# Sliding-window attention in half-units of 64-query tiles, in front of a routed MLP

## What was changed

A unit is now worked in two halves, one per head (plain) or per pair of residues (dilated). A plain half-unit is nine 64-query tiles of 96 keys, a dilated one twelve tiles of 48 queries (computed as 64) of 80 keys. K is stored once. Score tiles contract over the 64 rows of one half and write 64 output rows, so each uses a quarter of the array; the halves alternate, and then the column groups. A half-unit's scores fill one bank with 480 columns on 128 partitions, so softmax has 8 passes per batch instead of 14. P is transposed in up to six tiles of 128 rows into two banks: ScalarE copies out the first three tiles, VectorE the rest. The product with V takes 64 stationary columns, in alternating column groups. V is loaded with an overlap of 32 rows for each 64 (plain) or 48 (dilated) rows. The masks are built from two smaller parts, and the stores of the result follow the new tiling.

```diff
-        vn = [... [KP, NQ, 2, D + 1] if u < 2 else [K1, 2, 2, DIL, D + 1] ...]
-        KT = [[at(WORK, f"KT{i}{half_}", [P, WINDOW + S], f32) for half_ in range(2)] for i in range(2)]
+        vn = [... [PK, PTILES, 2, D + 1] if u < 2 else [DK, DPARTS, 2, DIL, D + 1] ...]
+        KT = [at(WORK, f"KT{i}", [P, WINDOW + S], f32) for i in range(2)]
...
+PQ, PK, PTILES = 64, 64 + WINDOW, S // 64
+PBLK = (PTILES + 1) // 2
+DQ, DK, DPARTS = 48, 48 + WINDOW, 3
+DBLK = 2 * DPARTS
+SW = 480
+PT_A = 3
...
+            def scores(b, u):
...
+                for h in range(2):
+                    pe.matmul(bank[h][:, 0:SW].rearrange("p (t c) -> p t c", t=nt), ident16, (m_plain if u < 2 else m_dil)[:, :, :],
+                              start=True, stop=False)
...
+                    tiles = [(t % 2, t // 2, PQ * t) for t in range(PTILES)]
...
+                    tiles = [(c, DPARTS * hh + a, HALF * hh + CL * c + DQ * a) for hh in range(2) for a in range(DPARTS) for c in range(2)]
+                for i, (g, j, at_) in enumerate(tiles):
+                    for h in range(2):
+                        rows = slice(D * h, D * h + D)
+                        last[h] = pe.matmul(bank[h][PQ * g:PQ * g + PQ, j * nk:(j + 1) * nk], QT[u % 2][rows, at_:at_ + PQ],
+                                            KT[u % 2][rows, at_:at_ + nk], start=False, stop=(i >= len(tiles) - 2))
...
+            def transposed(b, m):
...
+                for part, bk, ev in ((range(PT_A), 2, pt_a), (range(PT_A, nt), 3, pt_b)):
+                    if not (isinstance(b, int) and b * HU + m == 0):
+                        pe.wait_ge(ev, b * HU + m)
+                    for i, j in enumerate(part):
+                        rows = PQ if u < 2 and j == PBLK - 1 else P
+                        last = pe.transpose(bank[bk][0:nk, i * P:i * P + rows], pr[0:rows, j * nk:(j + 1) * nk], ident[0:rows, 0:rows])
+                    last.then_inc(t_done, 1)
...
+            def values(b, m):
...
+                for j in range(nt):
+                    for g in range(2):
+                        if u < 2:
+                            t = min(2 * j + g, PTILES - 1)
+                            c0, vt = PQ * t, vn[u][:, t, h, :]
+                        else:
+                            c0, vt = P * j + PQ * g, vn[u][:, j % DPARTS, j // DPARTS, 2 * g + h, :]
+                        last = pe.matmul(bank[4 + h][PQ * g:PQ * g + PQ, j * (D + 1):(j + 1) * (D + 1)], PT[h][0:nk, c0:c0 + PQ], vt,
+                                         start=True, stop=True)
...
             def batch(b, behind, last=False):
...
+                for u in range(4):
...
+                    scores(b, u)
+                    for it in groups[0]:
                         item(b, it, rings)
+                    if lag:
+                        transposed(b, 2 * u - 2)
+                    for it in groups[1]:
+                        item(b, it, rings)
+                    if lag:
+                        transposed(b, 2 * u - 1)
+                    for it in groups[2]:
+                        item(b, it, rings)
+                    if lag:
+                        values(b, 2 * u - 2)
+                        values(b, 2 * u - 1)
...
+            def pt_rest(b, m):   # VectorE
...
+                nc.vector.tensor_copy(PT[h][0:nk, PT_A * P:PT_A * P + w], bank[3][0:nk, 0:w]).then_inc(pt_b, 1)
```

More of the change, by code:

```diff
@@ L37 @@
 MASKED = -1e30
-QP, KP = 96, 128
+QP = 96
 NQ = S // QP
@@ L81, with groups_of @@
 FIRST_ROWS = -(-TG // (SR + 1)) + 1
-def pair_of(s):
-    return max(u for u in range(4) if FIRST_QUAD[u] <= s)
 def is_q(item):
     return item[0] == "q"
-def items_of(n, first, last):
-    return [it for it in STEP_ITEMS[n] if not (first and it[0] in "dl") and not (last and it[0] == "q" and it[1] >= UNITS)]
+def groups_of(u, first, last):
+    q = [] if last and u == 3 else [("q", 4 * (u + 1) + j) for j in range(4)]
+    x = [it for it in STEP_X[u] if not (first and it[0] in "dl")]
+    return q[0:2], q[2:3] + x[0:1], x[1:] + q[3:]
 def ring(first, last):
-    seq = [it for n in range(QUADS) for it in items_of(n, first, last)]
+    seq = [it for u in range(4) for group in groups_of(u, first, last) for it in group]
     out = {}
@@ L102, in ring @@
         number = it[1] if is_q(it) else sum(1 for o in seq[:k] if not is_q(o))
-        back = seq[k - 2] if k >= 2 else ("q", 2 + k)
+        back = seq[k - 2] if k >= 2 else ("q", 2 + k) if first or k else ("x",)
         out[it] = (k % 2, number, back)
@@ L147, in build @@
         win_raw = at(IN_SPLIT, "win_raw", [P, KD, F2], f32, 32 * KB)
-        xo_p = at(STAGE, "xo_p", [QP, NQ, 4, D], f32)
-        xo_d = at(STAGE, "xo_d", [QD, 2, DIL, 4, D], f32)
+        xo_p = at(STAGE, "xo_p", [P, PBLK, 4, D], f32)
+        xo_d = at(STAGE, "xo_d", [P, DPARTS, 2, 4, D], f32)
+        probs = [[at(STAGE, f"probs{i}{h}", [P, SW], f32) for h in range(2)] for i in range(2)]
+        PT = [at(STAGE, f"PT{i}", [PK, DBLK * P], f32) for i in range(2)]
+        assert cursor[STAGE] <= STAGE + 32 * KB
         raw1 = at(STAGE, "raw1", [P, KD, F1], f32, 0)
@@ L196, in build @@
         MASKS = MISC + 512
[L197 to L203, removed]
+        ident16 = at(MASKS, "ident16", [P, P], bf16)
+        m_plain = at(MASKS, "m_plain", [P, PBLK, PK], bf16)
+        m_dil = at(MASKS, "m_dil", [P, DBLK, DK], bf16)
+        mx = [at(MASKS, f"mx{i}", [P, DBLK], f32) for i in range(2)]
+        rec = [at(MASKS, f"rec{i}", [P, DBLK], f32) for i in range(2)]
+        den = [at(MASKS, f"den{i}", [P, DBLK], f32) for i in range(2)]
         R = cursor[MASKS]
@@ L374, in build, with blocks, parts_of @@
         y_bank = [bank[0], bank[1], bank[7]]
[L376 to L383, removed]
+        def blocks(u):
+            return (PBLK, PK) if u < 2 else (DBLK, DK)
+        def parts_of(u):
+            return (P + PQ if u < 2 else PT_A * P), blocks(u)[1]
         @block.sync
         def _(sp):
-            qv = [a.rearrange("b h (i p) d -> b h p i d", p=QP) for a in (q, k, v)]
+            qv = [a.rearrange("b h (i p) d -> b h p i d", p=QP) for a in (q, k)]
             qd = [a.rearrange("b h (t p r) d -> b h p t (r d)", p=QD, r=DIL) for a in (q, k)]
@@ L423, in _ @@
                 free_qk = [sp.snap(b * UNITS + (4 * (u + 1) - UNITS)) for u in range(4)]
-                free_v = [sp.snap(b * QUADS + (LAST_QUAD[u] + 1 - QUADS)) for u in range(4)]
+                free_v = [sp.snap(b * HU + (2 * u + 2 - HU)) for u in range(4)]
                 bb = sp.snap(b)
@@ L562, in _ @@
[L562 to L568, removed]
+                                    pattern=[[-1, P]], channel_multiplier=1).then_inc(consts, 1)
@@ new lines, in _ @@
+            for m, q0 in ((low_q, 0), (high_q, PQ)):
+                nc.gpsimd.affine_select(out=m, in_=m, compare_op=ALU.is_ge, fill=MASKED, base=WINDOW - q0,
+                                        pattern=[[-1, PK]], channel_multiplier=1).then_inc(cst, 1)
+            pool.wait_ge(cst, 7)
+            for m, q0 in ((low_q, 0), (high_q, PQ)):
+                nc.gpsimd.affine_select(out=m, in_=m, compare_op=ALU.is_gt, fill=MASKED, base=q0,
+                                        pattern=[[1, PK]], channel_multiplier=-1).then_inc(cst, 1)
@@ L569, in _ @@
+            pool.wait_ge(cst, 9)
+            nc.gpsimd.affine_select(out=low_q, in_=low_q, compare_op=ALU.is_ge, fill=0.0, base=PQ - 1,
+                                    pattern=[[0, PK]], channel_multiplier=-1).then_inc(parts_done, 1)
+            nc.gpsimd.affine_select(out=high_q, in_=high_q, compare_op=ALU.is_ge, fill=0.0, base=-PQ,
+                                    pattern=[[0, PK]], channel_multiplier=1).then_inc(parts_done, 1)
             nc.gpsimd.affine_select(out=tri, in_=tri, compare_op=ALU.is_ge, fill=1.0, base=0,
@@ L616, in _ @@
                 win_split(b)
[L617 to L622, removed]
+                pool.wait_ge(o_ev, HU * b + 4)
+                whole = (PBLK - 1) * P
+                pool.dma_start(xb[0:whole, 0:DM // 2].rearrange("(i p) w -> p i w", p=P),
+                               xo_p[:, 0:PBLK - 1].rearrange("p i h d -> p i (h d)")).then_inc(xo_st[0], 16)
+                pool.dma_start(xb[whole:S, 0:DM // 2], xo_p[0:S - whole, PBLK - 1].rearrange("p h d -> p (h d)")).then_inc(xo_st[0], 16)
+                pool.wait_ge(o_ev, HU * (b + 1))
+                xd = xb[:, DM // 2:DM].rearrange("(a q c r) w -> c r q a w", q=DQ, c=2, r=2)
+                for c in range(2):
+                    for r in range(2):
+                        pool.dma_start(xd[c, r], xo_d[PQ * c:PQ * c + DQ, :, r].rearrange("p a h d -> p a (h d)")).then_inc(xo_st[1], 16)
                 if b == 0:
                     bias_by_token()
-            pool.wait_ge(xo_st[0], 16 * B)
-            pool.wait_ge(xo_st[1], 32 * B)
+            pool.wait_ge(xo_st[0], 32 * B)
+            pool.wait_ge(xo_st[1], 64 * B)
             pool.sem_inc(who_in, 1)
@@ L746, in item @@
```

(195 more changed lines are left out.)

163 lines of the change are left out of this document (68 added, 95 removed).

## The program it belongs to

```python
# q, k, v: (4, 8, 576, 64), float32
scores = scale * np.matmul(q, k.transpose(0, 1, 3, 2))
rel = pos[:, None] - pos[None, :]
mask_plain = (rel >= 0) & (rel < 32)                        # heads 0 to 3
mask_dil = (rel >= 0) & (rel < 128) & (rel % 4 == 0)        # heads 4 to 7
scores = np.where(masks[None], scores, -1e9)
attn = np.exp(scores - max); attn = attn / sum
x = np.matmul(attn, v)            # -> 2304 tokens x 512
# top-1 of 8 experts: g * (relu(x @ w1[e]) @ w2[e]), 512 -> 1024 -> 512
# then a dense layer: act(x @ w_in) @ w_out, 512 -> 2048 -> 512,
# act(h) = h above 1, 0 below -1, (h + 1)^2 / 4 between
```

## Where the time went without the edit

| | us |
|---|---|
| three runs | 883.67, 877.55, 882.89 (median 882.89) |
| profiled execution | 878.38, span 876.7 |
| TensorE, matmul busy | 812.5 (93% of the span) |
| TensorE, weight load busy | 710.8 (81%) |
| VectorE busy | 384.7 (44%) |
| ScalarE busy | 359.3 (41%) |

### Profiler output for the unedited kernel

The page is one execution under the profiler, slowest core; times in us unless marked ns, Lnnn a source line. Parts: engine busy times, 40 slices in busy tenths (PEclk is TensorE's granted clock), DMA queues, the critical chain, the costliest instruction groups (busy, mean ns, idle before and its releaser), DMA issues.

```text
span 876.7 us, 15429 instructions
## 1 busy us (share of the span) xinstructions
PE 812.5 (93%) x5603; PEld 710.8 (81%) x5604; DVE 384.7 (44%) x773; ACT 359.3 (41%) x703; POOL 123.0 (14%) x178
## 2 busy tenths in 40 slices
PE   5999998186999999899999999999999999999994
PEld 4999997065888888687888898888888888899993
DVE  3878777841222112524454334443433444344441
ACT  4778775231222222524543333343333344344431
POOL 3341330011111011114100110020011001011001
PEclk9999999588999999999999999999999999999997
DMA  8986741395111112461123354242235424010000
GB/s 173 214 190 172 196 119 54 119 271 79 48 36 39 44 48 72 131 145 36 49 96 96 139 183 140 102 169 99 97 136 182 145 100 134 4 37 37 1 1 36
DMA packets 85894, 91.37 MB, mean 104 GB/s; under 512 B 53972, under 2 KB 59604, under 8 KB 85332
## 3 DMA queue, kind: packets, MB, share of 16 engines
q1 hardware_dynamic: 77380, 70.99, 28.1%
q0 software_dynamic: 5728, 14.71, 5.9%
q10 hardware_dynamic: 2736, 4.98, 1.7%
HBM read 75.69 MB, written 14.96 MB: 103 GB/s over the span
## 4 chain that ended last, share of the span: by engine, by line
PE 84%; DVE 4%; ACT 3%; issue 3%; DMA 3%; POOL 1%; POOLq 0%; ACTq 0%; SPq 0%; DVEq 0%
PE bank L888 21%; PE bank L890 21%; PE bank L889 21%; PE bank L790 5%; PE bank L818 3%; PE bank L971 2%; PE bank L953 2%; PE bank L900 2%; PE bank L803 2%; PE bank L780 1%; DMA xt<-x_tokens,who 1%; DMA token_by_row<-sorted_tok 1%; PE bank L983 1%; PE bank L873 1%; PE bank L743 1%
## 5 line engine op out<-in xcount | busy, mean ns | idle before, releaser
L1211 ACT ACTIVATE above<-bank,minus 128x384 f32<-128x384 f32 x96 | 55.8, 581 | 175.1 <-DVE ramp L1466 175.1
L1474 DVE TENSOR_TENSOR ramp<-ramp,above 128x384 f32<-128x384 f32 x96 | 53.6, 558 | 103.5 <-ACT ramp L1212 103.5
L1408 DVE TENSOR_TENSOR hT_l<-bank,hT_h 128x512 fp32r<-128x512 f32 x36 | 24.9, 691 | 142.7 <-ACT hT_h L1130 142.7
L1478 DVE TENSOR_TENSOR g_l<-ramp,g_h 128x384 fp32r<-128x384 f32 x96 | 53.6, 558 | 73.2 <-ACT g_h L1232 73.2
L1466 DVE TENSOR_SCALAR ramp<-bank 128x384 f32<-128x384 f32 x96 | 53.4, 556 | 66.1 <-PE bank L890 66.1
L1232 ACT ACTIVATE g_h<-ramp 128x384 fp32r<-128x384 f32 x96 | 50.4, 525 | 72.5 <-DVE ramp L1474 42.2
L888 PE MATMUL bank<-yT_a,win_h 128*128 128x384 f32 x192 | 64.7, 337 | 0.7 <-DVE yT_a L1459 0.7
L890 PE MATMUL bank<-yT_a,win_l 128*128 128x384 f32 x192 | 64.8, 337 | 0.0
L890 PE MATMUL bank<-yT_b,win_l 128*128 128x384 f32 x192 | 64.8, 337 | 0.0
L888 PE MATMUL bank<-yT_b,win_h 128*128 128x384 f32 x192 | 64.6, 337 | 0.0
L888 PE MATMUL bank<-w_h,xT_h 128*128 128x512 f32 x144 | 58.7, 408 | 6.3 <-DVE w_l L1398 3.5
(11 more groups left out here) (221 smaller groups left out, 1786.8 us busy)
## 6 DMA issues: line engine op xcount, KB each, us to landing
sw<-in_moe_w SPq DMA_DIRECT2D x64, 512.0 KB, 5.5
raw<-in_moe_w SPq DMA_DIRECT2D x16, 512.0 KB, 6.6
y_sorted<-y_sb ACTq DMA_DIRECT2D x19, 256.0 KB, 5.5
qn<-in_q SPq DMA_DIRECT2D x32, 144.0 KB, 3.2
kn<-in_k SPq DMA_DIRECT2D x32, 144.0 KB, 3.7
yraw<-y_sorted SPq DMA_DIRECT2D x6, 768.0 KB, 6.4
win_raw<-in_moe_w_in SPq DMA_DIRECT2D x4, 1024.0 KB, 8.2
vn<-in_v SPq DMA_DIRECT2D x16, 144.0 KB, 2.7
```

Source lines behind the costliest of these rows:

```text
L1211: nc.scalar.activation(above[f % 2], u_bank[f % 3][:, 0:TG], ACT.Relu, bias=minus1).then_inc(r_done, 1)
L1408: nc.vector.tensor_tensor(hT_l[:, cs, :].rearrange("p c t -> p (c t)"), bank[3 + half_][:, :], hT_h[:, cs, :].rearrange("p c t -> p (c t)" ...
L1474: nc.vector.tensor_tensor(ramp[f % 2], ramp[f % 2], above[f % 2], ALU.add).then_inc(g_done, 1)
L1478: nc.vector.tensor_tensor(g_l[f % 2], ramp[f % 2], g_h[f % 2].bitcast(f32), ALU.subtract).then_inc(gl_done, 1)
```

## Expected

TensorE was taken to bound attention, with the DMA engines as next limit. Savings of perhaps 4 to 5 us in each of three batches and 7 in the last sum to about 20, giving 863 us, 8 chances in 10 between 850 and 879.

## On the chip

Change in run time: -1.4%.

| | us |
|---|---|
| after, 10 runs | 871.36 median (864.1 to 884.65) |
| before, 10 runs beside them | 882.88 median (877.55 to 886.55) |
| ratio | 0.986, 95% interval 0.9833 to 0.9887 |
| profiled execution | 864.1, span 862.5 (before 878.38 and 876.7) |

A forecast was written before the change was run, and what follows sets the result against it.

The forecast's parts named there:

- what the forecast said of it: Attention, new tiles run one after another at the old rate per column: a batch 2 to 3 us longer.
- The estimate of the batch: Attention: one batch falls from about 34 us to near 27 us as neighbours in other quarters overlap.
- Scores were put at 6.5 us: Attention, score tiles with masks: from about 12.5 us a batch to about 6.5, with two or more overlapping.
- V was put at 5.5 us: Attention, product with V in column halves: from about 8.5 us a batch to 5.5.
- The rest: Attention: transposes and logits stay nearly the same at about 13 us a batch; changes of tile form add 1 to 2.
- which batches gain: Attention: the first three batches save perhaps 4 to 5 us each, the last 7, about 20 us in sum.
- The DMA engines' share: Attention: DMA engines, busy 0.74 to 0.90 until 115 us, become the next limit, nearly full at 30 us a batch.
- full rate in attention: Attention before the change: TensorE sets the pace, busy 33.99 of 35 us at full clock.

## Looking back

### Why the prediction was nearly right: the batch was sized well, the stages that gained were not

**What set the outcome.** The time fell because score tiles in different quarters of the array run at the same time. In a steady batch the distance from one taking of logits to the next fell from 34.0 to 34.3 us to 27.65 us. With the same score tiles ordered so that neighbours share a quarter, the distance was 33.9 us and the kernel took 890.8 us, 19.4 more than the changed kernel and 8 more than the one before. Those 8 us don't come from the steady batch but from the start: in that kernel's profiled execution, of 894.9 us, the logits of the first batch are taken at 77.87 us, before at 60.02, with TensorE at half rate until after 45 us. With V's products ordered so that neighbours share a column half, it was 30.5 us and the kernel took 878.3 us. The two overlaps are worth 6.3 and 2.9 us a batch, 9.2 together where 6.5 were gained. So, if the two add up, the new tiling without them would be some 2.7 us a batch slower than the old one, which is what the forecast said of it (2 to 3 us); no run took away both. In the order of the score tiles the half of the rows and the PSUM bank change together, and no run separates them. For V the bank is the same in both orders.

**The estimate of the batch.** Forecast were 27 us, measured 27.65. Scores were put at 6.5 us with their masks: a unit measures 0.51 us from masks to scores and about 1 us of scores, four of them 6 us. V was put at 5.5 us and takes about 6. The rest, transposes, logits and changes of tile form, was put at 14 to 15 us and is some 15.7, with the share of the changes not measured. The Trainium skill, "TensorEngine Tiling (Array Packing)", section Theoretical Speedup, gives up to 2 times for each dimension of at most 64. The trace agrees, below these bounds: 60 against 23 ns a pass, or 2.7 times, where both dimensions are halved, and 46 against 30 ns, or 1.5 times, where only the columns are.

**The step that failed: which batches gain.** The forecast had the DMA engines nearly full at 30 us a batch, with 4 to 5 us saved in each of the first three batches and 7 in the last, 20 in all. The marks (TensorE takes the logits of a batch in the middle of the next one) show another order. Up to the first mark, some one and a half batches, nothing was gained and 1.65 us were lost (61.67 us, before 60.02). Then came 6.6 and 6.4 us, and 3.4 us from the last mark to VectorE's one-hot step, which ends attention's part: 14.8 us in all. The DMA engines' share was no bound at 30 us a batch. From 80 to 115 us they were busy 0.90, TensorE 34.41 of 35 us, and the batch took 27.65 us.

**Why the start gained nothing.** K of the second batch arrives at about 35 us, whatever TensorE does, and the faster TensorE asks for it sooner. TensorE's first transposes of the second batch and of its third unit, in the kernel before, which has no wait for K between 10 and 170 us:

```profile
35.48 0.41 PE L738 MATMUL bank<-ident,qn 96*128 96x96 f32 x3
...
51.52 0.42 PE L743 MATMUL bank<-ident,qn 72*128 72x72 f32 x4
```

In the changed kernel, with TensorE's wait in brackets:

```profile
34.95 0.69 PE L742 MATMUL bank<-ident,qn 96*128 96x96 f32 x6 [1.31 <-DMA kn<-in_k]
...
51.10 1.19 PE L747 MATMUL bank<-ident,qn 72*128 72x72 f32 x8 [3.50 <-DMA kn<-in_k]
```

At these points the changed kernel is only 0.5 and 0.4 us ahead of the one before: what it gains up to them is spent in waiting. From the second to the first mark it takes 10.5 us where the kernel before takes 8.4, for a reason told under the second wait.

**The first wait.** With TensorE kept busy before the first scores, it ran at full rate from 9.8 us and was done with the first batch's scores at 29.2 us, but it then waited 6.83 us for this K and took up work at 36.08 us, where the changed kernel does at 34.95. So the low rate early on isn't the cause. What stands ahead of this K is SyncE's first stream, 36 transfers of the first batch that follow one another from 0.95 to 22 us, three small ones and the first piece of w_in; K is issued at 27.4 us. The change adds to that stream itself, since V with its overlap takes 20 transfers a batch instead of 16: the kernel before has 32 transfers, done at 20.5 us, and issues this K at 26.4. A quarter of w_in's bytes moved K by 2.1 us and the total by nothing clear. V's later transfers come behind it, and leaving them out (with TensorE kept busy) left the 6.1 us wait as it was.

**The second wait.** The wait of 3.5 us that ends at 51.10 us is for the K of the second batch's third unit, issued from 42.1 us, behind the second piece of w_in. It stayed with a quarter of w_in's bytes (3.6 us) and with V's later transfers cut to a fraction of their packets (2.4 us), and it went when these were left out or when the piece of w_in was put two units later. So it hangs on the sequence of transfers and not on V's packets or w_in's bytes alone. It costs more than itself. The granted clock in the changed kernel:

```profile
50.00:52.00 2.00, 0.90 (x8) 0.93 (x9) 0.00 (x0) 0.14 (x1) 1.82 (x6) 0.58 1.10 294
52.00:55.00 3.00, 3.00 (x18) 2.48 (x17) 1.44 (x3) 1.80 (x5) 2.84 (x5) 0.50 0.86 251
55.00:58.00 3.00, 3.00 (x41) 2.38 (x41) 0.54 (x3) 2.41 (x6) 2.92 (x4) 0.64 0.42 75
```

TensorE idles and its granted clock falls to 0.50 (1.2 GHz). The work from 51.10 to 57.10 us takes 6.0 us; the same instructions take 3.4 us in the kernel with w_in's piece put later, so 2.6 us are lost on top of 3.5. In that kernel the first mark comes 4.2 us earlier, 21.4 us after its first transposes of the second batch instead of 26.7, but smaller waits for K behind it and longer batches leave 1.3 us of this at the one-hot step. This the forecast didn't have: it took full rate in attention from a kernel without gaps. The Trainium skill, "TensorE: Matmul & The Clock Gate", section Part 1: The HAM clock gate, says that a hardware block sets the gate from how busy the engine has lately been, at two levels only. These rows agree, where 0.58 and 0.64 are means of stretches with both levels.

**From 14.2 to 11.5 us.** The profiled pair of executions differs by 14.2 us, the medians by 11.5. The traces show a later step whose length varies, the gather of tokens into the first expert tile behind routing. The chain of what ended last has it in the changed kernel's profile as:

```profile
178.34 12.41 DMA xt<-x_tokens,who
```

In that of the kernel with w_in's piece moved:

```profile
176.70 17.89 DMA xt<-x_tokens,who
```

From the one-hot step to the end the changed kernel's profile has 722.7 us and the kernel before 722.1 (its gather took 12.1 us); the kernel with w_in moved has 730.6. In the profiles of ten kernels, these three among them, it took 12.1 to 18.0 us, over 16 in five of them, and the stretch from the one-hot step to the end took 722 to 731. Why its length varies, and what it was in the untraced runs, stays open, so this is a likely reason for the 2.7 us and not a shown one.

**What stays open.** No run shortened SyncE's first stream itself, for example with fewer and larger transfers, and none put the piece of w_in later with TensorE kept busy, so how much of the start could be had isn't known, nor what fills the 7 to 8 us from K's issue at 27.4 us to its arrival.

### What to carry to other kernels

Small products gain from quarters of the array only if consecutive instructions sit in different quarters: the same tiles in another order cost 6.3 us a batch, nearly all of the 6.5 gained. When a stage that is bound by TensorE gets shorter, compare the moment when each input arrives with the new moment of need, above all at the start, where the loads of the first batches stand in one line; a mean share of busy DMA engines didn't show that. Price a new gap of TensorE with the half rate that follows it.

### What the runs showed of the hardware that was not expected

- A wait of TensorE costs more than itself, by the work at half rate behind it. After the wait of 3.50 us the work up to the next product with V took 6.0 us instead of 3.4, so 2.6 were lost. With TensorE kept busy before the first scores, after the wait of 6.83 us it took 5.35 us instead of 3.28 (six transposes 1.20 instead of 0.69), so 2.1 were lost.
- TensorE can stay at half rate for long at the start though it is busy. For the kernel before, the changed one and the one with serial scores the granted clock column reads 1.00 from 10 to 45 us, but the rows show half the pace: the changed kernel's two masks take 0.96 to 0.98 us instead of 0.58. That ended between 14.02 and 15.83 us in the kernel before (a mask of 0.60 us, then one of 0.38), between 19.06 and 19.85 in the changed one, and after 45.6 us in the one with serial scores. The same instructions of TensorE were at full rate by 16.56 us with V's transfers cut down and still at half rate at 26.56 us with w_in's piece put later, so the order of the tiles alone doesn't set it. The Trainium skill, "TensorE: Matmul & The Clock Gate", section Part 1: The HAM clock gate, warns that the trace's events of the gate can be unreliable; here the durations decided.
- Four quarters together start a pass every 23 ns on average (36 passes in 1.04 us, less the latency of one, 248 ns).
